# Linear attention in halves of 64 tokens, values stacked over the state in one tile, the later scores masked by GpSimd

## The diff under test

A chunk is cut into two halves of 64 tokens.

- Scores are formed only inside a half: 16 products of 64x64 take the place of 8 of 128x128. Those of the first half lie in partitions 0 to 63 and those of the second half in 64 to 127.
- `asked` holds, for each half, the masked scores and the scaled queries of a head pair, and `keyed` holds the values of the half over the state in front of it. So one product of up to 128 rows gives values times scores plus state times queries. Each output is now two rounds of 16 products of 64 columns (`ya`, `y`) in place of 12 and 16 of 128 columns.
- VectorE masks the first half's scores. The second half's are copied by ScalarE and masked in place by GpSimd.
- The sums are formed per half (32 small products for 16). VectorE adds them to get a middle state and a state at the end of the chunk, with three operations for two. ScalarE copies the middle state, the state and the queries of one head each to their places. The last chunk now has a sum too.
- In the MLP's steps the sum and the state stand one step ahead of the outputs.

```diff
+HC = CH // 2
+KR = HC + DH
...
-            if not (kind in ("sum", "state", "kt", "kx") and c == NCH - 1) and not (kind == "kx" and b < KEYS_FROM)]
+            if not (kind == "kx" and b < KEYS_FROM) and not (kind == "blk" and c == 0)]
...
-        sch += attention(0, c, "sum", "y", "state") + EARLY.get(c, [])
+        sch += attention(0, c, "sum", "ya", "state", "mid")
         if c + 1 < NCH:
-            sch += attention(0, c + 1, "scores")
+            sch += attention(0, c + 1, "blk", "scores")
+        sch += attention(0, c, "y") + EARLY.get(c, [])
...
-FIRST = {"pair": (0, 13), "stat": (5, 19), "scores": (1, 7, 10, 14, 18, 22), "y": (7, 10, 14, 18, 22, 25),
+FIRST = {"pair": (0, 13), "stat": (5, 19), "scores": (1, 7, 10, 14, 18, 22), "y": (7, 10, 14, 18, 22, 26),
          "load": (None, 3, 7, 10, 14, 18, 26), "inv": (None, 4, 8, 11, 15, 19, 28), "scale": (None, 5, 9, 12, 16, 20, 30),
-         "kx": (0, 6, 9, 13, 17, None, 31), "ux": ((6, 8), (17, 19)),
+         "kx": (0, 6, 9, 13, 17, 21, 31), "ux": ((6, 8), (17, 19)),
          "wlo": ((1, 1, "w1"), (2, 1, "w2"), (6, 2, "w1"), (7, 2, "w2")), "x": (15, 26), "gate": (25, 36),
          "taps": ((16, 16, 17, 17, 19, 19, 20, 20, 21, 21, 23, 24), (29, 29, 31, 31, 32, 32, 33, 33, 34, 34, 35, 35))}
-LATER = {"pair": (0, 6), "stat": (2, 9), "scores": (None, 1, 6, 10, 14, 18), "y": (2, 6, 10, 14, 18, 21),
+LATER = {"pair": (0, 6), "stat": (2, 9), "scores": (None, 1, 6, 10, 14, 18), "y": (2, 6, 10, 14, 18, 22),
          "load": (None, None, 3, 6, 10, 14, 22), "inv": (None, None, 4, 7, 11, 15, 24), "scale": (None, None, 5, 8, 12, 16, 26),
-         "kx": (None, 1, 5, 9, 13, None, 27), "ux": ((5, 7), (13, 15)),
+         "kx": (None, 1, 5, 9, 13, 17, 27), "ux": ((5, 7), (13, 15)),
...
-                slots[s] += attention(n, c, "sum", "y", "state") if c >= 0 else []
+                if c >= 0:
+                    slots[s - 1] += attention(n, c, "sum", "state", "mid")
+                    slots[s - 1] += attention(n, c + 1, "blk") if c + 1 < NCH else []
+                    slots[s] += attention(n, c, "ya", "y")
...
-            early = [st for st in steps if st[0] in ("sum", "y", "state", "scores")]
+            early = [st for st in steps if st[0] in ("sum", "ya", "y", "state", "scores")]
...
-        v_in = sb("v_in", [128, 2, NP, VW])
+        keyed = sb("keyed", [128, 2, 2, NP, VW])
         lam = sb("lam", [128, NP, CW])
         kd = sb("kd", [128, NP, CW])
         fin = sb("fin", [128, 2, NP])
         ends = sb("ends", [128, NP * CW + 1])
         starts = sb("starts", [128, NP, CW])
-        qd = sb("qd", [128, 2, NP, CH])
+        asked = sb("asked", [128, 2, 2, NP, 2, HC])
         kdT = sb("kdT", [128, 4, NP, 32])
-        scores = sb("scores", [128, 2, NP, CH])
-        state = sb("state", [128, 2, NP, DH])
-        blocks = sb("blocks", [128, 2, NP, 2 * DH])
-        state_new = sb("state_new", [128, NP, DH])
+        state = sb("state", [128, NP, DH])
+        middle = sb("middle", [128, NP, DH])
...
-        evens_odds = ctx.enter_context(nc.psum_tensor("evens", [128, 2, NP, 128], F32))
-        evens, odds = evens_odds[:, 0], evens_odds[:, 1]
+        evens_odds = ctx.enter_context(nc.psum_tensor("evens", [128, 2, NP * 128], F32))
+        by_head = evens_odds[:, :, 0:NP * HC].rearrange("j e (p t) -> j e p t", p=NP)
+        key_sums = evens_odds[:, :, NP * HC:NP * (HC + DH)].rearrange("d a (p v) -> d a p v", p=NP)
...
-                return (q_in2, k_in2, a_in2), (lam2, kd2, qd[:, 1])
-            return (q_in, k_in, a_in), (lam, kd, qd[:, c % 2])
+                return (q_in2, k_in2, a_in2), (lam2, kd2)
+            return (q_in, k_in, a_in), (lam, kd)
 
         def tokens(t):
 
             return t[:, :, 1:CW]
+
+        def by_halves(t):
+
+            return t.rearrange("d p (a t) -> d a p t", a=2)
+
+        def place_of(half, e):
+
+            return e if half == 0 else 1 - e
...
+                if (b, c) == (0, 0):
+                    sp.wait_ge(s_clear, 1)
                 wait_for(sp, s_y, b * NCH + c - 1)
-                sp.dma_start(v_in[:, c % 2], v[b, c]).then_inc(s_v[c % 2], 16)
+                for a in range(2):
+                    rows = slice(a * HC, (a + 1) * HC)
+                    sp.dma_start(keyed[rows, c % 2, a], v[b, c, rows]).then_inc(s_v[c % 2], 16)
...
+            pool.memset(keyed[:, :, :, :, :], 0.0).then_inc(s_clear, 1)
             pool.wait_ge(s_sets, 6)
 
             pool.affine_select(out=mask[:, :], in_=mask[:, :], compare_op=ALU.is_ge, fill=0.0, base=0,
                                pattern=[[1, 128]], channel_multiplier=-1).then_inc(s_consts, 1)
 
-            pool.wait_ge(s_xc, NCH - 1)
-            for name, table in (("cos", fold_cos), ("nsin", fold_nsin)):
-                for dst, part_ in ((w_hi[name], 0), (w_lo[name], 1)):
-                    pool.dma_start(dst[:, :, :], table[part_]).then_inc(s_wload[WN.index(name)], 16)
-
             for w in SCHEDULE:
                 kind, b, a, f = w
-                if kind == "out" and b < B - 1:
+                if kind == "mask":
+                    n = b * NCH + a
+                    formed = asked[HC:CH, n % 2, 1, :, :, :].rearrange("j p f t -> j (p f) t")
+                    pool.wait_ge(s_consts, 2)
+                    wait_for(pool, s_maskb, n)
+                    pool.wait_ge(s_late, n + 1)
+                    pool.affine_select(out=formed, in_=formed, compare_op=ALU.is_ge, fill=0.0, base=0,
+                                       pattern=[[0, 2 * NP], [1, HC]], channel_multiplier=-1).then_inc(s_maskb, 1)
+                    if n == NCH - 1:
+                        pool.wait_ge(s_xc, NCH - 1)
+                        for name, table in (("cos", fold_cos), ("nsin", fold_nsin)):
+                            for dst, part_ in ((w_hi[name], 0), (w_lo[name], 1)):
+                                pool.dma_start(dst[:, :, :], table[part_]).then_inc(s_wload[WN.index(name)], 16)
+                elif kind == "out" and b < B - 1:
...
-                elif kind == "scores":
+                elif kind == "scale":
                     n = b * NCH + a
-                    if a > 0:
-
-                        act.wait_ge(s_st, updates(n - 1))
-                        wait_for(act, s_y, n - 1)
-                        for e in range(2):
-                            rows = slice(64 * e, 64 * e + 64)
-                            last = act.activation(blocks[rows, (a + 1) % 2, :, e * DH:(e + 1) * DH],
-                                                  state[rows, (a + 1) % 2], ACT.Copy)
-                        last.then_inc(s_blk, 1)
+                    act.wait_ge(s_qd, n + 1)
+                    moved = asked[:, n % 2]
+                    act.activation(moved[64:64 + DH, 0, :, 0, :], moved[0:DH, 0, :, 1, :], ACT.Copy).then_inc(s_dup, 1)
+                    act.activation(moved[0:DH, 1, :, 0, :], moved[64:64 + DH, 1, :, 1, :], ACT.Copy).then_inc(s_dup, 1)
+                elif kind == "mask":
+                    n = b * NCH + a
+                    act.wait_ge(s_sc, n + 1)
+                    act.wait_ge(s_dup, 2 * n + 2)
+                    act.activation(asked[HC:CH, n % 2, 1, :, :, :], by_head[HC:CH, ::-1].rearrange("j e p t -> j p e t"),
+                                   ACT.Copy).then_inc(s_late, 1)
+                elif kind == "mid":
+                    n = b * NCH + a
+                    act.wait_ge(s_mid, n + 1)
+                    wait_for(act, s_y, n - 1)
+                    for e in range(2):
+                        last = act.activation(keyed[0:DH, a % 2, 1, :, 64 * e:64 * e + DH], middle[64 * e:64 * e + DH, :, :],
+                                              ACT.Copy)
+                    last.then_inc(s_midc, 1)
+                elif kind == "blk":
+                    n = b * NCH + a
+                    act.wait_ge(s_st, updates(n - 1))
+                    wait_for(act, s_y, n - 1)
+                    for e in range(2):
+                        last = act.activation(keyed[64:64 + DH, a % 2, 0, :, 64 * e:64 * e + DH],
+                                              state[64 * e:64 * e + DH, :, :], ACT.Copy)
+                    last.then_inc(s_blk, 1)
                 elif kind == "kt" and b < KEYS_FROM:
-                    act.wait_ge(s_kdT, updates(b * NCH + a))
-                    wait_for(act, s_sum, updates(b * NCH + a) - 1)
+                    act.wait_ge(s_kdT, b * NCH + a + 1)
+                    wait_for(act, s_sum, b * NCH + a)
...
-            dve.memset(blocks[:, :, :, :], 0.0).then_inc(s_sets, 1)
+            dve.memset(asked[32:64, :, 1, :, 0, :], 0.0).then_inc(s_sets, 1)
...
-                    dve.tensor_tensor(qd_, q_t[:, :, :], tokens(lam_), ALU.mult).then_inc(s_qd, 1)
+                    dve.tensor_tensor(asked[:, n % 2, :, :, 1, :], by_halves(q_t[:, :, :]), by_halves(tokens(lam_)),
+                                      ALU.mult).then_inc(s_qd, 1)
...
```

(121 more changed lines are left out.)

## The computation

```python
state = np.zeros((B, H, D, D))
for t in range(S):
    state = alpha[:, :, t, :, None] * state + einsum('bhd,bhe->bhde', k[:, :, t], v[:, :, t])
    y[:, :, t] = einsum('bhd,bhde->bhe', q[:, :, t], state)
x = y, heads side by side                                    # (4, 768, 384)
x = (sigmoid(causal_conv5(x, conv_w)) * (x @ w_val)) @ w_out
u = x + real(fft2(x)); un = layernorm(u)
out = u + max(un @ w_ch1, 0) @ w_ch2
```

## Where the time went without the edit

| | before |
|---|---|
| median of 3 runs | 548.92 us (548.6 to 549.03) |
| span of the profiled execution | 546.9 us |
| TensorE (PE) busy | 539.7 us, 99% |
| VectorE (DVE) busy | 397.7 us, 73% |
| ScalarE (ACT) busy | 207.3 us, 38% |
| GpSimd (POOL) busy | 13.0 us, 2% |
| one state operation of VectorE (L976), 128x192 | 0.35 us |
| copy of the turned keys by ScalarE (L744), 128x512 | 0.60 us |
| copy of the state blocks by ScalarE (L738), two of 64x192 | 0.72 us |

### One profiled run, no edit

How to read it: one execution, slowest core, us unless ns; L and a number is a source line. 1 busy time by engine, 2 the same in 40 slices (tenths; PEclk the granted TensorE clock), 3 DMA queues, 4 the chain that set the end, 5 groups by cost and what they waited for, 6 DMA issues and landing times.

```text
span 546.9 us, 13458 instructions
## 1 busy us (share of the span) xinstructions
PE 539.7 (99%) x5539; PEld 519.1 (95%) x5539; DVE 397.7 (73%) x874; ACT 207.3 (38%) x487; POOL 13.0 (2%) x29
## 2 busy tenths in 40 slices
PE   8999999999999999999999999999999999999997
PEld 7989999899999999999999999999999999999997
DVE  8998889989857786989767486998936484653322
ACT  5555554424352135325262134325334133422221
POOL 0010000000000000000000000000000000000000
DMA  8878111444212010455322001246300000022000
GB/s 267 245 271 302 44 44 55 125 153 129 71 53 75 31 44 24 135 138 172 96 62 68 29 1 45 85 139 189 90 1 30 28 2 1 1 59 78 13 28 30
DMA packets 36301, 47.21 MB, mean 86 GB/s; under 512 B 11632, under 2 KB 25200, under 8 KB 35984
## 3 DMA queue, kind: packets, MB, share of 16 engines
q1 hardware_dynamic: 34080, 40.97, 25.3%
q0 software_dynamic: 1728, 5.11, 2.7%
q10 hardware_dynamic: 432, 0.27, 0.2%
HBM read 35.32 MB, written 11.01 MB: 85 GB/s over the span
## 4 chain that ended last, share of the span: by engine, by line
PE 92%; DVE 5%; issue 1%; ACT 1%; DVEq 0%; POOL 0%; POOLq 0%
PE bank L1083 44%; PE bank L1172 27%; PE evens L1110 4%; PE bank L1157 4%; PE bank L1152 3%; PE bank L1240 2%; PE bank L1203 2%; PE sums L1134 2%; DVE w_lo L1006 1%; PE bank L1179 1%; PE bank L1274 1%; PE bank L1209 1%; PE bank L1284 1%; PE sums L1119 1%; DVE h_lo L1065 0%
## 5 line engine op out<-in xcount | busy, mean ns | idle before, releaser
L1065 DVE SCALAR_TENSOR_TENSOR h_lo<-bank,h_hi 128x256 fp32r<-128x256 f32 x144 | 60.1, 418 | 93.9 <-ACT h_hi L802 89.5
L1083 PE MATMUL bank<-unT_hi,w_hi 128*128 128x256 f32 x432 | 123.3, 285 | 0.9 <-DVE h_lo L1065 0.7
L1083 PE MATMUL bank<-unT_lo,w_hi 128*128 128x256 f32 x432 | 122.2, 283 | 0.0
L802 ACT ACTIVATE h_hi<-bank 128x256 fp32r<-128x256 f32 x144 | 55.0, 382 | 175.3 <-PE bank L1083 175.1
L1083 PE MATMUL bank<-unT_hi,w_lo 128*128 128x256 f32 x432 | 121.4, 281 | 0.0
L1172 PE MATMUL bank<-w_hi,h_hi 128*128 128x384 f32 x288 | 98.8, 343 | 0.0
L1172 PE MATMUL bank<-w_lo,h_hi 128*128 128x384 f32 x288 | 97.6, 339 | 0.0
L1172 PE MATMUL bank<-w_hi,h_lo 128*128 128x384 f32 x288 | 97.3, 338 | 0.0
L1083 PEld LDWEIGHTS bank<-unT_hi,w_hi 128*128 128x128 f32 x432 | 81.2, 188 | 3.3 <-DVE h_lo L1065 1.2
L1083 PEld LDWEIGHTS bank<-unT_hi,w_lo 128*128 128x128 f32 x432 | 81.6, 189 | 0.0
L1083 PEld LDWEIGHTS bank<-unT_lo,w_hi 128*128 128x128 f32 x432 | 81.4, 189 | 0.0
(11 more groups left out here) (187 smaller groups left out, 958.5 us busy)
## 6 DMA issues: line engine op xcount, KB each, us to landing
v_in<-in_v_dram SPq DMA_DIRECT2D x24, 224.0 KB, 3.0
w_raw<-in_w_dram SPq DMA_DIRECT2D x2, 2304.0 KB, 10.6
a_in<-in_alpha_dram SPq DMA_DIRECT2D x44, 96.9 KB, 2.3
q_in<-in_q_dram SPq DMA_DIRECT2D x44, 96.0 KB, 2.2
k_in<-in_k_dram SPq DMA_DIRECT2D x44, 96.0 KB, 2.3
turned_blocks<-turned SPq DMA_DIRECT2D x15, 256.0 KB, 2.3
kdT<-turned_blocks SPq DMA_DIRECT2D x60, 64.0 KB, 2.0
out_dram<-u POOLq DMA_DIRECT2D x18, 192.0 KB, 2.3
```

Of the source, the lines that this page charges most:

```text
L802: act.activation(h_hi[:, f % HBUF, :], ps[:, 0:GW], ACT.Relu).then_inc(s_hi, 1)
L1065: dve.scalar_tensor_tensor(h_lo[:, f % HBUF, :], ps[:, 0:GW], 0.0, h_hi[:, f % HBUF, :].bitcast(F32), ALU.max, ALU.subtract).then_inc(s_re ...
L1083: last = pe.matmul(ps, l, r, start=(i == 0), stop=(i == len(mms) - 1))
```

## Expected

TensorE was taken to bound the kernel nearly everywhere (99% busy), VectorE batch 0. Savings of about 10.5 us in batches 1 to 3 and 1 to 2 us in batch 0 led to 537.5 us, range 529 to 547.

## Timing with the edit

The edit cost 10.3% of the run time.

| | before | after |
|---|---|---|
| median | 548.92 us (548.39 to 549.64, 5 runs) | 604.24 us (603.98 to 608.37, 5 runs) |
| ratio, with its 95% interval | | 1.1028 (1.0999 to 1.1058) |
| span of the profiled execution | 546.9 us | 606.6 us |

The change costs 55 us. The page of the kernel after, parts 1 and 4, answers to the table of before and to the earlier trace rows: TensorE is at 92% where it was at 99%, and its share of the chain falls from 92% to 81%.

What follows compares the result with a forecast made beforehand.

Steps and rivals of the forecast that it cites:

- TensorE's own time: Attention overlapped with the MLP, per chunk: state product's 0.66 us gone, scores 1.10 to about 0.60, sums 0.36 more, values unchanged.
- The mask of 0.65 us on VectorE: Batch 0: VectorE's mask falls from 1.22 to about 0.65 us per chunk.
- ScalarE's 2 us more per chunk: ScalarE's added work: about 2 us per chunk, by its copy of 0.60 us and its pair of 0.72 us.
- the slack of GpSimd: GpSimd's masking of scores was said to have over a step of slack.
- Batch 0 is bound by VectorE: Batch 0: VectorE's queue nearly full, period about 5.9 us; 0.2 to 0.4 us saved per chunk, 1 to 2 in all.
- at 38% busy it can carry that: ScalarE, 38% busy, was expected to carry about 2 us more work per chunk.
- such short instructions still flow: Value products, 64 of 64 columns for 32 of 128: time unchanged, judged by sums at 11 ns each.
- whatever leaves TensorE's queue leaves the time, as long as no other engine comes to hold it: Attention overlapped with the MLP, batches 1 to 3: TensorE work removed shortens the time, about 10.5 us over 18 chunks.
- The rival named for a slower kernel: ScalarE waits for scaled queries, h_hi late, TensorE stands about 0.8 us a chunk, no gains: near 556 us; slower 0.13.

## Looking back

### Why the prediction was wrong

The prediction was 537.5 us, within 529 to 547, and the kernel took 604.24 us where it had taken 548.92. It sized the work on TensorE fairly well and failed on the order of the engines around it. The main cause of the outcome is that TensorE, busy almost without a break before, came to wait. In the two profiles its idle time rose by 22 us in the prologue and by 21 us in the three overlapped stretches, and at a lower granted clock the products that the change did not touch took 20 us longer. Against this stand 8 us of attention won in the overlapped stretches; in the prologue the attention's own products took 5 us more.

**TensorE's own time: near.** Per chunk it forecast scores from 1.10 to about 0.60 us, sums from 0.36 to 0.72, and the product of the state with the queries, 0.66 us, gone at no cost to the rest. Measured in batch 2, from each matmul's start to the next: scores 1.09 to 0.62, sums 0.37 to about 0.75 (a mean with the last chunk, which has half as many), outputs 1.54 to 1.10, which is 0.44 won and not 0.66. That makes 2.7 us in this batch in place of the 3.5 forecast. The mask of 0.65 us on VectorE (0.68), ScalarE's 2 us more per chunk (2.15: 0.59, two of 0.41, and 0.74), and the slack of GpSimd (0.66 us, never waited for by TensorE) came out as forecast.

**The step that failed first: "Batch 0 is bound by VectorE", and of ScalarE's 2 us more, "at 38% busy it can carry that".** The prologue was to gain 1 to 2 us and lost 36.7 of the measured 59.7 us between the profiled spans. ScalarE had the time for its copies but not the place. Its queue is in order. The copy of the later scores stood behind a sigmoid that waits for TensorE's convolution, while TensorE's next sums waited for the copy. So what had run side by side became one chain, in which the sums of five chunks started 1.2 to 3.5 us after TensorE was free, 10.1 us together. An experiment isolates it: with that copy alone moved ahead of the convolution, the kernel took 593.1 us in place of 604.2, and the prologue ended at 69.9 us in place of 83.6. With VectorE masking both halves and no copy of scores at all it ended at 69.3 us. VectorE, busy for 42.9 of 46.9 us before, was busy for 45.0 of 83.6 us after: it no longer bound anything.

**The second failed step: "such short instructions still flow".** It was read from one run of 32 sums. Inside a run the pace held nearly: 12 to 13 ns per sum where 11 was read, and 17 ns per output where 15 was counted on. But the runs were broken by stops. With only the output products of the old kernel cut into twice as many of half the width, it took 562.4 us in place of 548.6, 13.8 us more, with stops of 2.6 and 3.8 us inside a run in the prologue, each ending 1.3 to 1.6 us after a packet of the instruction queue landed. Five such stops, 7.6 us, stand in the changed kernel's prologue. In the MLP's steps short runs alternate with long products, and cutting the products cost only 3.4 us there over three batches.

**The rest of the prologue.** With the copy moved, the prologue ended at 66.3 to 69.9 us in three profiles; letting ScalarE also copy the middle state ahead of the queries gave 64.7 us, a gain that is not clear of that spread. The 8 us over the 57.0 us that the instruction count alone gives in the kernel before remain unassigned. The causes do not add up like terms of a sum: with fewer instructions, waits for the middle state grew in the place of the stops.

**The MLP's steps: "whatever leaves TensorE's queue leaves the time, as long as no other engine comes to hold it".** The condition was stated, and it failed. TensorE won 2.2 to 2.7 us per batch and the stretches grew by 9.3, 6.2 and 7.5 us net. Two waits came in. The second round of outputs waited 10.0 us for ScalarE's copy of the middle state. Eight sums waited 11.1 us for their turned keys, because the sum had moved one step ahead and the keys' way through memory had not. With sum and key load back in their old step, the second round of outputs and the next scores one step later, and the two copies of ScalarE moved, only 3.3 us of the latter were left, and the kernel took 584.1 us. With the load of the keys placed one step earlier instead, and the same copies moved, these waits came to 17.0 us: the load then waited for the keys' way out to memory.

**The clock, absent from the sum.** Before, TensorE was granted 1.00 throughout. After, it had 0.76 in the prologue, and behind the six stops of 1.9 to 3.1 us in the MLP's steps stretches at the lower of its two levels, 1.2 and not 2.4 GHz. In 188.5 to 191.9 us, right after a stop of 3.1 us, the granted clock was 0.51. By this the products that nobody changed became longer: those of the prologue outside attention and convolution from 13.6 to 18.5 us, the convolution's from 10.3 to 15.2, the MLP's in batch 2 from 110.7 to 113.6. The Trainium skill, "TensorE: Matmul & The Clock Gate", "Part 1: The HAM clock gate", says that the engine's clock follows how busy it has recently been; the trace agrees.

**The rival named for a slower kernel** was that ScalarE waits in order for VectorE's scaled queries and TensorE stands 0.8 us a chunk, for 556 us. The mechanism is there: at 184 us ScalarE stood 2.84 us for the queries and TensorE then 3.09 us for the middle state. With those copies moved, the kernel took 598.1 us. But it is a minor part, and its price was taken without the chain in the prologue, the keys, the instructions and the clock. Its sum does not come out either: 18 times 0.8 us of standing, with the scores' gain of 9 us gone, makes about 560 us and not 556.

### What to carry to other kernels

An engine's busy share says whether it can do more work, not whether its queue can: before a copy is handed to an engine, list what stands ahead of it in that queue, what those wait for, and who waits for the copy. If a producer is moved one step ahead, look first at when each of its inputs lands, DMA round trips included; an earlier place in the list did not make them land early enough here. And when products are cut into many short ones, count instructions per us as well as columns, above all where several runs follow each other with nothing long between.

### What the runs showed of the hardware

TensorE stopped in the middle of runs of short instructions, with no semaphore waited for. In the profiles of the changed kernel and of the eight experiments there are 36 such stops of 0.5 to 3.8 us, put down to "issue", and every one goes on 1.2 to 1.6 us after a 16,384-byte packet of the instruction queue had landed. Nearly all stand where a chunk has some 320 instructions (160 matmuls and as many weight loads) and the chunks follow closely. That short instructions outrun their loading is the reading that fits; the packets show it only indirectly. None of the 44 packets in the kernel before had such a stop behind it. A kernel with no work added and only its products cut in two became 2.5% slower by it. The scores of 64x64, in four corners of the array, ran at 19.5 ns per recorded instruction, where those of 128x128, two side by side, took 68 ns. In the changed kernel's MLP steps each of the six stops of 1.9 to 3.1 us was followed by a stretch at the lower clock, so that a wait cost more than its length. It is not a rule: with the middle state copied first, stops of 2.0 and 2.2 us at 397 and 424 us had none behind them.
